# Attention and projections on one core: order of fills, maxima, transfers and copies for head 0, and the place of tile 0's first projection

**Profiler page.** The page is one execution under the profiler, slowest core; times in us unless marked ns, Lnnn a source line. Parts: engine busy times, 40 slices in busy tenths (PEclk is TensorE's granted clock), DMA queues, the critical chain, the costliest instruction groups (busy, mean ns, idle before and its releaser), DMA issues.

```text
span 760.3 us, 21236 instructions
## 1 busy us (share of the span) xinstructions
PE 707.6 (93%) x7496; PEld 598.5 (79%) x7496; DVE 580.9 (76%) x1106; ACT 507.1 (67%) x924; POOL 371.0 (49%) x343
## 2 busy tenths in 40 slices
PE   2999999999999999999999999979899999999996
PEld 1678888888888888888888888867688888888884
DVE  5688988988989889888898898975765656565552
ACT  3499899898888998988889989874232222232421
POOL 2576866768658677686686775550101010100000
PEclk9999999999999999999999999998999999999998
DMA  4342243224322333234234422203001010101011
GB/s 155 93 111 64 80 101 105 80 62 109 109 62 78 95 101 84 62 108 110 62 105 112 130 75 48 49 2 112 14 14 29 14 28 14 28 14 28 14 28 28
DMA packets 41893, 51.68 MB, mean 68 GB/s; under 512 B 24768, under 2 KB 24768, under 8 KB 41856
## 3 DMA queue, kind: packets, MB, share of 16 engines
q1 hardware_dynamic: 41856, 51.18, 25.8%
HBM read 32.51 MB, written 4.72 MB: 49 GB/s over the span
## 4 chain that ended last, share of the span: by engine, by line
PE 61%; ACT 13%; DVE 13%; issue 11%; DMA 1%; ACTq 0%; DVEq 0%; POOL 0%; POOLq 0%; SPq 0%
PE h_ps L1014 12%; PE y_ps L1136 12%; PE smax_ps L935 8%; PE st_ps L959 7%; PE st_ps L960 5%; PE pv_ps L982 4%; PE pv_ps L984 4%; PE pv_ps L983 4%; ACT p_high L539 3%; DVE chunk_max L697 3%; DVE p_low L724 3%; ACT qT_low L525 2%; ACT p_pool L559 2%; ACT qT_high L529 2%; PE zt_ps L1116 2%
## 5 line engine op out<-in xcount | busy, mean ns | idle before, releaser
L697 DVE TENSOR_REDUCE chunk_max<-smax_ps 128x1 f32<-128x384 f32 (+1 forms) x480 | 247.8, 549 | 26.5 <-PE smax_ps L935 18.4
L435 POOL TENSOR_TENSOR p_low<-p_pool,p_high 128x576 f16<-128x576 f32 x128 | 165.6, 1298 | 132.1 <-ACT p_pool L559 132.0
L539 ACT ACTIVATE p_high<-st_ps 128x576 f16<-128x576 f32 x288 | 188.3, 654 | 57.4 <-PE st_ps L960 55.5
L959 PE MATMUL st_ps<-qT_high,kT_both 128*128 128x288 f32 x576 | 183.0, 331 | 14.0 <-DVE p_low L724 11.5
L935 PE MATMUL smax_ps<-kT_both,qT_high 128*128 128x384 f32 (+1 forms) x480 | 169.6, 384 | 2.8 <-DVE chunk_max L697 2.1
L982 PE MATMUL pv_ps<-v_parts,p_high 128*128 128x65 f16 x1440 | 159.1, 194 | 4.2 <-DVE x_all L758 4.2
L960 PE MATMUL st_ps<-qT_low,kT_one 128*128 128x288 f32 x576 | 162.4, 295 | 0.0
L983 PE MATMUL pv_ps<-v_parts,p_high 128*128 128x64 f16 x1440 | 156.9, 192 | 0.0
L984 PE MATMUL pv_ps<-v_parts,p_low 128*128 128x65 f16 x1440 | 156.0, 194 | 0.0
L982 PEld LDWEIGHTS pv_ps<-v_parts,p_high 128*128 128x128 f16 x1440 | 129.9, 98 | 29.9 <-issue 12.9
L959 PEld LDWEIGHTS st_ps<-qT_high,kT_both 128*128 128x128 f32 x576 | 108.6, 189 | 36.8 <-DVE p_low L724 24.1
(11 more groups left out here) (86 smaller groups left out, 1230.9 us busy)
## 6 DMA issues: line engine op xcount, KB each, us to landing
k_raw<-in_k SPq DMA_DIRECT2D x32, 288.0 KB, 3.4
q_raw<-in_q SPq DMA_DIRECT2D x16, 576.0 KB, 4.2
v_raw<-in_v SPq DMA_DIRECT2D x32, 288.0 KB, 3.3
kT_one<-kT_both SPq DMA_DIRECT2D x32, 288.0 KB, 4.2
out<-y_sb SPq DMA_DIRECT2D x36, 128.0 KB, 2.3
qT_high<-qT_high SPq DMA_DIRECT2D x15, 288.0 KB, 3.1
qT_low<-neg_max SPq DMA_DIRECT2D x128, 0.5 KB, 2.0
w_in_raw<-in_w_in SPq DMA_DIRECT2D x4, 512.0 KB, 5.0
```

The lines of the kernel that those rows point to most:

```text
L435: nc.gpsimd.tensor_tensor(weights_of(p_low, r, t), p_pool[:, s, :], weights_of(p_high, r, t), ALU.subtract).then_inc(pool_low, 1)
L539: nc.scalar.activation(weights_of(p_high, r, t).rearrange("p (g c) -> p g c", g=2), scores_of(n, t), ACT.Exp, scale=SM_SCALE)
L697: nc.vector.reduce_max(chunk_max[0:rows, m.j % 2, j, c:c + 1], smax_ps[(NCH * QT * m.j + o) % 2][0:rows, 0:CW], AX.X).then_inc(smax_reduce ...
L959: nc.tensor.matmul(bank, kT_both[:, r, keys], qT_high[:, s, queries], start=True, stop=False)
```

**Timings so far.**

| | before |
|---|---|
| median of 3 runs | 762.34 us |
| the profiled execution | 762.14 us, span 760.3 us |
| PE busy | 707.6 us (93%) |
| DVE busy | 580.9 us (76%) |
| ACT busy | 507.1 us (67%) |
| POOL busy | 371.0 us (49%) |
| chain that ended last | PE 61%, ACT 13%, DVE 13%, issue 11%, DMA 1% |

**Task.**

```python
def _attn_ref(q, k, v):
    q_pool = q.reshape(B, H, S // 2, 2, D).mean(axis=3)
    scores = 1.0 / np.sqrt(D) * np.matmul(q_pool, k.transpose(0, 1, 3, 2))
    scores = scores - np.max(scores, axis=-1, keepdims=True)
    attn = np.exp(scores)
    attn = attn / (np.sum(attn, axis=-1, keepdims=True) + 1e-09)
    return np.matmul(attn, v)

def _moe_ref(x, w_in, w_out, g_ln):
    h = x @ w_in                                   # 512 -> 1024
    e = np.exp(h - np.max(h, axis=-1, keepdims=True))
    solu = h * (e / (np.sum(e, axis=-1, keepdims=True) + 1e-09))
    ln = (solu - mean(solu)) / np.sqrt(var(solu) + 1e-06) * g_ln
    return ln @ w_out                              # 1024 -> 512
```

**Change tried.** VectorE's constant fills move ahead of head 0's query split, and GpSimd splits head 1's keys only after that split. Head 0's maxima go round four PSUM banks (the two of the score buffer that is not yet in use are added). Of the five transfers of head 0's maxima, SyncE issues three and ScalarE two; SyncE's loop starts four heads later. VectorE copies the middle chunk of head 0's turned queries. The first half of tile 0's projection moves behind the last score halves of head 31.

```diff
+        def maxima_bank(m, o):
+            if first_pair(m):
+                return (smax_ps[0], smax_ps[1], st_ps[1][:, 0, :], st_ps[1][:, 1, :])[o % 4]
+            return smax_ps[(NCH * QT * m.j + o) % 2]
...
         (sync)
-                    for j in range(QT):
+                    for j in range(3 if first_pair(n) else QT):
                         rows = P if j < FULL else HALF
                         sp.dma_start(qT_low[HALF:HALF + 1, s, j * P:j * P + rows].bitcast(fp32),
...
-            steps(sp, load, 0, UH, HEADS - UH, HEADS + 4, UH)
+            steps(sp, load, 0, 2 * UH, HEADS - UH, HEADS + 4, UH)
...
         (gpsimd, split_k)
+                if m.j == 1 and isinstance(m.i, int):
+                    pool.wait_ge(q_split, 1)
                 pool.wait_ge(k_loaded[r], m.count(lambda h: 16 * (h // 2 + 1)))
...
         (scalar, place_q)
+                if c == 1 and first_pair(m):
+                    return
...
+            def move_first_maxima(n):
+                if not first_pair(n):
+                    return
+                act.wait_ge(m_ready, 1)
+                for j in range(3, QT):
+                    rows = P if j < FULL else HALF
+                    act.dma_start(qT_low[HALF:HALF + 1, 0, j * P:j * P + rows].bitcast(fp32),
+                                  neg_max[0:rows, 0, j:j + 1],
+                                  allow_slow_non_contiguous=True).then_inc(m_moved[0], 16)
...
             def step(n):
+                move_first_maxima(n)
                 round_v(n)
...
         (vector)
+            nc.vector.memset(qT_low[HALF:P, :, :].bitcast(fp32), SHIFT_PART)
...
+            nc.vector.memset(kT_one[HALF:P, :, :].bitcast(fp32), 1.0).then_inc(fills, 1)
+            dve.wait_ge(fills, 1)
             dve.wait_ge(q_loaded[0], 16)
             nc.vector.tensor_tensor(q_sum[:, :, :], q_raw[:, 0, :, 0, :], q_raw[:, 0, :, 1, :],
                                     ALU.add).then_inc(q_pooled, 1)
...
-            nc.vector.memset(qT_low[HALF:P, :, :].bitcast(fp32), SHIFT_PART)
...
-            nc.vector.memset(kT_one[HALF:P, :, :].bitcast(fp32), 1.0).then_inc(fills, 1)
-            dve.wait_ge(fills, 1)
+            def queries_of_first(buffer, rows):
+                return buffer[rows, 0:2, CH * HALF:2 * CH * HALF].rearrange("p h (t c) -> p h t c", c=HALF)
+            def turned_first(rows):
+                return st_ps[0][rows, 0, 0:CW].rearrange("p (t h c) -> p h t c", h=2, c=HALF)
+            dve.wait_ge(q_turned, 2)
+            dve.wait_ge(q_placed, 1)
+            nc.vector.tensor_copy(queries_of_first(qT_low, slice(0, D)), turned_first(slice(0, D)))
+            nc.vector.tensor_copy(queries_of_first(qT_high, slice(0, D)), turned_first(slice(D, P)))
+            nc.vector.tensor_copy(queries_of_first(qT_high, slice(D, P)),
+                                  turned_first(slice(D, P))).then_inc(q_placed, 1)
...
         (vector, reduce_scores)
-                                     smax_ps[(NCH * QT * m.j + o) % 2][0:rows, 0:CW], AX.X).then_inc(smax_reduced, 1)
+                                     maxima_bank(m, o)[0:rows, 0:CW], AX.X).then_inc(smax_reduced, 1)
...
         (tensor, score_for_max)
-                if m.within(1, HEADS) or o >= 2:
+                if first_pair(m):
+                    if o >= 4:
+                        pe.wait_ge(smax_reduced, o - 3)
+                else:
                     pe.wait_ge(smax_reduced, m.count(lambda h: NCH * QT * h + o - 1))
-                nc.tensor.matmul(smax_ps[(NCH * QT * m.j + o) % 2][0:rows, 0:CW],
+                nc.tensor.matmul(maxima_bank(m, o)[0:rows, 0:CW],
...
         (tensor, step)
             def step(n):
+                begin_projections(n - 1, 1)
                 begin_projections(n - 1, 2)
                 begin_projections(n, 3)
                 turn_k(n + 1, 2)
                 score(n, 0)
...
                 score(n, 13)
                 begin_projections(n + 1, 0)
                 score_for_max(n + 2, 2)
-                begin_projections(n, 1)
                 weigh_values(n - 1, 9)
```

More of the change, by code:

```diff
@@ L670, in _ @@
         def _(dve):
+            nc.vector.memset(qT_low[HALF:P, :, :].bitcast(fp32), SHIFT_PART)
+            for part in (p_high, p_low):
+                nc.vector.memset(part[:, :, KT * SQ:KT * SQ + HALF], 0.0)
+            nc.vector.memset(averaging[:, :], 1.0 / P)
+            nc.vector.memset(v_parts[:, :, :, VW - 1:VW], 1.0)
+            nc.vector.memset(chunk_max[:, :, :, :], 0.0)
+            nc.vector.memset(kT_one[HALF:P, :, :].bitcast(fp32), 1.0).then_inc(fills, 1)
+            dve.wait_ge(fills, 1)
             dve.wait_ge(q_loaded[0], 16)
```

**Effect.** New time over old: 0.9906, so faster.

The changed kernel takes 755.23 us, the median of 4 executions (753.66 to 756.97), against 762.38 us for the kernel before: a ratio of 0.9906 with a 95% interval of 0.9877 to 0.9935, a gain of about 7.2 us. Its executions lie in two pairs, 753.66 and 753.84 us against 756.61 and 756.97 us. The traced one is the slowest, 756.97 us with a span of 755.1 us; against the traced execution before (762.14 us) it gains 5.17 us. The trace shows only this smaller gain; what may set the pairs apart comes with the last experiment.

What follows compares the result with a forecast made beforehand. Two stretches were taken to bound the time: the start of head 0, engines waiting in turn, and the passage from head 31 to the projections. 762.3 - 1.9 - 3.7 = 756.7 us, range 753.7 to 759.7.

Steps and rivals of the forecast that it cites:

- the passage: Head 31 to projections: score halves and value products fill the 2.12 us wait; gain 2.7 to 4.9, taken as 3.7 us.
- The fills: Start of head 0: fills first cost VectorE about 0.8 us, yet split queries come some 1.2 us earlier.
- The maxima: Head 0: over four banks reductions take 0.51 to 0.57 us each; maximum ready near 21.6 instead of 26.57 us.
- The transfers: Head 0: ScalarE issues its two only behind head 1's last key copy; scores at about 29.1 instead of 30.97 us.
- the term of head 0: Start of head 0: scores begin at about 29.1 us, where they began at 30.97; gain 1.9 us.
- The high case: Passage to projections, clock kept high: the first projection's second half ends near 521.1 instead of 525.99 us; gain 4.9.
- the low case: Passage to projections, clock still falling: the first projection's second half ends near 523.3 instead of 525.99 us; gain 2.7.

Runs made afterwards that it cites:

- the last experiment: Changed kernel plus ten unread products ahead of head 31's score half 12 and ten ahead of tile 0's second projection: 752.29 us, ratio 0.9881.

**Why the prediction was right.**

The forecast was 756.7 us (753.7 to 759.7) as a sum of 1.9 us from head 0 and 3.7 from the passage of the last head to the projections; 755.23 us was measured. Direction and mechanisms held, the sizes less so. In the traced executions head 0 gave 3.17 us, 1.3 more than forecast, and the passage 2.0, 1.7 less, so that their sum, 5.2 for 5.6 us, came out close partly by luck. The median lies lower still, probably by the clock in places that the forecast did not look at.

**The main cause.** Two gains that add up. Head 0's scores begin 3.17 us earlier (27.80 instead of 30.97 us), and the first projection behind the last scores ends 2.0 us earlier still where the clock falls and up to 4.0 where it doesn't. With the changes to head 0 alone the kernel took 759.31 us (ratio 0.9972, interval 0.9956 to 0.9989), with the moved projection alone 758.08 us (0.9955, 0.9938 to 0.9972). With everything but the four banks, the scores began at 31.41 us, later than before the change: of the changes to head 0 it is the banks that the gain hangs on. Fills, held key split and VectorE's copies were not run one by one; together, without the four banks, they had the maxima ready 2.1 us earlier (24.48 instead of 26.59 us), and ScalarE's late transfers took that back.

**The fills.** It was argued that they cost 0.8 us and that the split queries would still come 1.2 us earlier. They came 0.5 us earlier (9.43 to 8.90). VectorE starts its fills only at 1.33 us and begins the query sum at 6.55 instead of 5.17, a cost of 1.4; the three query steps shrank from 4.25 us to 2.35. Half of that is the held split of head 1's keys: the step that subtracts the queries' high part took 1.80 us beside it and 0.76 without. The other half was not foreseen: the query sum took 1.63 us beside GpSimd's split of head 0's keys, which the change leaves where it was (4.8 to 6.2 us in both traces), and 0.76 behind it, where the fills have moved the sum. The Trainium skill, "SBUF — State Buffer", section "SBUF: two separate sides", says that VectorE and GpSimd share a pair of ports and that, when a VectorE operation with two inputs in SBUF meets a GpSimd operation that reads SBUF, the first to start blocks the other for its whole instruction. The trace before agrees: both slowed steps, of this kind, ended 0.61 us behind the GpSimd operation beside them (6.80 against 6.19 us, 9.42 against 8.81).

**The maxima.** Reductions at 0.51 to 0.57 us were to end near 21.4 us and leave the maximum ready at 21.6; it was ready at 21.65. Two misses cancelled: the first key copy came at 12.68 us and not at 12.0, but the reductions ran at 0.47 us each, back to back.

**The transfers.** That little of these 5 us would arrive was the main point, and its mechanism is right: ScalarE reaches its transfers only with head 1's last key copy. The size was off: scores at 29.1 us were forecast, 27.80 measured. Head 1's turn ended 0.6 us earlier than reckoned, ScalarE issues while it copies (both start at 25.27 us) instead of 0.5 us later, and the second transfer landed in 1.8 us, not 2.0. So the term of head 0 is mis-sized, 1.9 for 3.17 us. The forecast's own parts do not add up to its 29.1 either: 25.8, 0.5, 0.6 and 2.0 give 28.9 us, and 29.5 with two issues. With all five transfers on SyncE the scores began at 26.05 us, so the split over two queues costs 1.75 us. The split saves SyncE 1.3 us of issue time (five issues take 3.12 us, three take 1.82) and loses more, because the second engine comes late. The Trainium skill, "Trainium Kernel Development and Optimization", section "Key Constraints", says that issuing from several engines saves only issue time. These runs agree: from either queue a transfer landed 1.8 to 2.0 us after its issue.

**The passage.** Forecast was 4.9 us with the clock kept high and 2.7 if it falls; both are too much. The traces show 2.0 to 2.2 where the clock is at half for 6.9 us (the changed kernel, and the moved projection alone) and 3.4 where it is so for 3.4 us (all five transfers on SyncE). Without a fall they show 4.0 (with ten products that nobody reads put into TensorE's wait in the last head: VectorE's maximum of the projection at 518.80 us instead of 526.01, less the 3.2 of head 0) and 3.9 (head 0's maxima over two banks, with nothing put into that wait). The high case stops at 4.0 on a wait that the forecast left out: VectorE's last weight split ends only at 514.98 us and 15 of the 24 products wait for it; its cast took 1.78 us instead of 0.69. In the low case the score halves and value products that fill the old wait run at half clock themselves (508.61 to 515.17 us).

**Not foreseen.** Two more waits of TensorE, ahead of the second projection of the first and of the last tile, decide by the clock behind them: 5.7 us for 24 products or 7.1 to 8.6. They exist before and after the change, and between traces they make 1.6 us in the first tile and up to 2.9 in the last. The changed kernel's median thus seems to owe part of its 7.2 us to which executions were drawn. The two traces, alike in the clock at the passage and behind both of these waits, give 5.2 us. Of the executions of the kernel before that were taken later, 11 of 30 lie at 759.3 to 759.7 us; from that group to the changed kernel's lower pair (753.7 to 753.8) it is about 5.7 us, though the two were not taken together.

**What to carry to other kernels.**

When a result of one engine is needed by another soon, hang its transfer on an engine that is free at that moment: an idle second queue that stands behind another wait in program order comes later than a longer series on the first. Where two engines pass banks to and fro, count banks until the slower engine runs without gaps; here four in place of two shortened 15 steps by 2.8 us. And look at the clock behind each wait of TensorE before believing a gain of a few microseconds: traces at unlike clocks differ by as much as the change.

**What the runs showed of the hardware.**

The same wait of TensorE did not always bring the clock down: ahead of tile 0's second projection it waited 2.56 us in the changed kernel and 2.56 us in a kernel with ten more products in the last head, and the 24 products behind took 7.31 and 5.72 us. In the wait of 2.3 us in the last head the clock fell in the changed kernel, and with head 0's maxima over two banks it did not. With that wait filled by products that nobody reads, neither of two traces showed a fall there.

At the start of the program the granted clock reads 1.00 while the products run at half rate: in the kernel before a score product of 288 columns took 0.24 us up to about 35 us and 0.13 us after it, and 0.24 us is also what it took in the changed kernel where the clock read 0.50. With four banks the full rate came at about 16.4 us (a weight load of 128x128 took 0.29 us at 15.53 and 0.19 at 16.85); with two banks put back, the score products still took 0.24 us up to about 36 us. The pace of the maxima did not need that rate: the first reductions over four banks already stood 0.47 us apart. The rate was lost again in head 1's first maxima, still over two banks, before the wait for the transfers began at 25.23 us. The changed kernel by stretch (the granted clock is the third figure from the end of a line):

```profile
22.00:24.00 2.00, 1.49 (x4) 0.69 (x4) 1.93 (x5) 0.00 (x0) 0.63 (x1) 0.87 0.31 95
24.00:26.00 2.00, 1.22 (x5) 0.64 (x5) 1.51 (x5) 0.49 (x1) 0.25 (x1) 0.50 0.04 0
...
32.00:34.00 2.00, 1.99 (x10) 1.65 (x9) 1.15 (x3) 1.96 (x5) 0.06 (x1) 0.57 0.03 9
```

So it stood at 0.50 from about 23.5 to 33.7 us, and head 0's first scores ran at half rate after the change as before it.

VectorE's cast of the last weight part took 0.69 us in the changed kernel and 1.78 us with the clock kept high, where GpSimd's low part ran in the same stretch (511.78 to 513.16 us); in the trace with two banks, whose clock stayed high too, it again took 1.78 us beside that low part. Faster scores moved the two onto each other.
